# Gate logits of the next layer: one 128-column stationary block, or four of 32 columns

**Profiler page.** The page is one execution under the profiler, slowest core; times in us unless marked ns, Lnnn a source line. Parts: engine busy times, 40 slices in busy tenths (PEclk is TensorE's granted clock), DMA queues, the critical chain, the costliest instruction groups (busy, mean ns, idle before and its releaser), DMA issues.

```text
span 1475.1 us, 28936 instructions
## 1 busy us (share of the span) xinstructions
PE 1421.9 (96%) x10177; PEld 1321.9 (90%) x10178; DVE 846.8 (57%) x1758; ACT 539.2 (37%) x798; POOL 189.9 (13%) x169
## 2 busy tenths in 40 slices
PE   7999999999996999999999999998999999999996
PEld 7999999999996889999989889987988889989995
DVE  6767787787786445545566646436355355254432
ACT  3445455454553324424244424223133133133210
POOL 1001101101124310010101011013011111110100
PEclk9989999999997999999999999998999999999998
DMA  3354234234324423424323415116144243135111
GB/s 106 103 165 130 77 118 141 84 111 141 88 62 153 131 93 108 143 54 143 125 100 121 143 45 158 29 44 223 43 155 158 92 172 99 57 137 168 57 31 35
DMA packets 128184, 160.14 MB, mean 109 GB/s; under 512 B 54028, under 2 KB 101132, under 8 KB 119952
## 3 DMA queue, kind: packets, MB, share of 16 engines
q1 hardware_dynamic: 116560, 126.11, 27.9%
q0 software_dynamic: 11440, 33.25, 6.0%
q10 hardware_dynamic: 144, 0.28, 0.1%
HBM read 120.95 MB, written 43.70 MB: 112 GB/s over the span
## 4 chain that ended last, share of the span: by engine, by line
PE 91%; DVE 3%; DMA 2%; issue 1%; SPq 1%; POOL 1%; ACT 1%; DVEq 0%; POOLq 0%; ACTq 0%
PE ps L1278 10%; PE ps L1280 9%; PE ps L1279 9%; PE ps L1292 9%; PE ps L1293 9%; PE ps L1294 9%; PE ps L1184 8%; PE ps L1158 7%; PE ps L1130 3%; PE ps L1131 2%; PE ps L1132 2%; PE ps L1256 2%; PE ps L1144 2%; PE ps L1189 1%; PE ps L1249 1%
## 5 line engine op out<-in xcount | busy, mean ns | idle before, releaser
L1278 PE MATMUL ps<-xT_hi,w_hi 128*128 128x256 f32 x1184 | 342.6, 289 | 13.8 <-DVE xT_lo L1011 13.2
L1280 PE MATMUL ps<-xT_lo,w_hi 128*128 128x256 f32 x1184 | 337.4, 285 | 0.0
L1279 PE MATMUL ps<-xT_hi,w_lo 128*128 128x256 f32 x1184 | 337.2, 285 | 0.0
L654 ACT ACTIVATE hT_hi<-ps 128x512 fp32r<-128x512 f32 x148 | 88.4, 598 | 519.3 <-PE ps L1280 519.3
L1023 DVE SCALAR_TENSOR_TENSOR hT_lo<-ps,hT_hi 128x512 fp32r<-128x512 f32 x148 | 102.1, 690 | 274.1 <-ACT hT_hi L654 274.1
L1278 PEld LDWEIGHTS ps<-xT_hi,w_hi 128*128 128x128 f32 x1184 | 229.4, 194 | 18.3 <-issue 11.9
L1292 PE MATMUL ps<-w_hi,hT_hi 128*128 128x512 f32 x592 | 232.4, 393 | 0.0
L1293 PE MATMUL ps<-w_lo,hT_hi 128*128 128x512 f32 x592 | 230.7, 390 | 0.0
L1294 PE MATMUL ps<-w_hi,hT_lo 128*128 128x512 f32 x592 | 230.3, 389 | 0.0
L1279 PEld LDWEIGHTS ps<-xT_hi,w_lo 128*128 128x128 f32 x1184 | 229.4, 194 | 0.9
L1280 PEld LDWEIGHTS ps<-xT_lo,w_hi 128*128 128x128 f32 x1184 | 229.2, 194 | 0.0
(11 more groups left out here) (185 smaller groups left out, 2099.8 us busy)
## 6 DMA issues: line engine op xcount, KB each, us to landing
w_raw<-w SPq DMA_DIRECT2D x64, 1024.0 KB, 6.6
qk<-qk_in SPq DMA_DIRECT2D x64, 320.0 KB, 4.0
xs<-routed SPq DMA_DIRECT2D x156, 128.0 KB, 3.1
vv<-v_in SPq DMA_DIRECT2D x32, 256.0 KB, 3.3
routed<-nobody_row SPq DMA_DIRECT2D x20, 264.0 KB, 3.5
v_last<-v_last_in SPq DMA_DIRECT2D x32, 64.0 KB, 2.8
xs<-routed SPq DMA_DIRECT2D x24, 64.0 KB, 3.3
out<-ys,id_i POOLq DMA_INDIRECT x44
```

What stands on the lines that cost most here:

```text
L1278: t_.matmul(o, hi[:, k, cols], xT_hi[:, k, 0:w * P], start=(k == 0), stop=False)
L1279: t_.matmul(o, lo[:, k, cols], xT_hi[:, k, 0:w * P], start=False, stop=False)
L1280: last = t_.matmul(o, hi[:, k, cols], xT_lo[:, k, 0:w * P], start=False, stop=(k == KT - 1))
```

**Timings so far.**

- time, median of 3 runs: 1468.37 us
- time of the profiled execution: 1476.76 us
- its span: 1475.1 us
- TensorE products busy: 1421.9 us (96%)
- TensorE weight loads busy: 1321.9 us (90%)
- VectorE busy: 846.8 us (57%)
- ScalarE busy: 539.2 us (37%)
- GpSimd busy: 189.9 us (13%)
- chain that ended last: PE 91%, DVE 3%, DMA 2%
- L1256 in that chain: 2%

**Task.**

```python
def _moe2_ref(x, w_gate, w1, w2):
    logits = x @ w_gate                      # 4608 x 512 by 512 x 8
    expert_idx = np.argmax(logits, axis=1)
    ...
    for e in range(E):
        xe = x[expert_idx == e]
        h = np.maximum(xe @ w1[e], 0.0)      # 512 -> 1024
        ye = h @ w2[e]                       # 1024 -> 512
        out[mask] = gate_w[mask, None] * ye
```

**Modification.** The stationary operand of each logits product, 128 tokens of `yT`, is cut into four blocks of 32 tokens. Each block is multiplied with the same eight columns of `wg2` and writes the 32 PSUM partitions of its tokens, which places it in one of four column groups of the array. The sums over `k` and all else stay as they are; `ps_L` holds the same numbers afterwards.

```diff
                     pe.wait_ge(s_yTsb, u * 2)
                     for t in range(2):
                         for k in range(KT):
-                            last = t_.matmul(ps_L[:, t, :], yT[:, t, k, :], wg2[:, k, :], start=(k == 0), stop=(k == KT - 1))
+                            for c in range(0, P, Q):
+                                last = t_.matmul(ps_L[c:c + Q, t, :], yT[:, t, k, c:c + Q], wg2[:, k, :],
+                                                 start=(k == 0), stop=(k == KT - 1))
                     last.then_inc(s_L, 1)
```

**Predicted.** TensorE was taken to bound the first expert layer, with logits costing 21 x 1.68 = 35 us. 64 passes of 26 ns kept 1.67 us a unit, plus 0 to 5 us likeliest; forecast 1467 us, from 1443 to 1484 us.

**After the run.** New time over old: 0.991, so faster.

With the four column groups the kernel took 1455.98 us (median of 4 runs, 1453.04 to 1457.38), against 1468.38 us before (1466.02 to 1472.62): a ratio of 0.991, 95% interval 0.9882 to 0.9937, so 12.4 us less.

What follows compares the result with a forecast made beforehand.

Steps and rivals of the forecast that it cites:

- likeliest case: Logits of the first expert layer: 64 passes of 26 ns take 1.67 us a unit, plus 0 to 5 us; same 0.38.
- TensorE bounds the layer: First expert layer: TensorE busy 480 of 486 us; next layer's logits in its chain, 1.68 us a unit, 35 us in all.
- The shortest pairs in the trace before: Load and product pairs of the ranks, starting 22 to 30 ns apart, cited beside 26 ns for a 32-column pass.
- The gain by overlap: Logits: four groups together take 26 to 40 ns, a unit 0.4 to 0.6 us; kernel loses 23 to 27 us; faster 0.37.
- half of the overlap: Logits of the first expert layer: half the gain from groups loading and multiplying at the same time, about 1456 us.
- A few tenths of a microsecond a unit for entering and leaving the groups: Around each unit's logits: cost of the smaller groups, within the likeliest case of plus 0 to 5 us.
- The slower end: Logits: each narrow pass has a 42 ns floor, a unit takes 2.7 us, kernel 21 us more, 1490 us; slower 0.25.

**Why the prediction was right in its range and wrong in its likeliest case.**

The main cause: four column groups of TensorE load and multiply at the same time. The logits of a unit (up to 256 rows of one expert) hold TensorE for 0.65 us instead of 1.68 us, on the path of all 21 units of the first expert layer, and the kernel falls from 1468.38 to 1455.98 us. With the same 64 narrow passes put in an order in which neighbouring products share a column group, a unit's logits took 1.42 us and the kernel 1470.54 us: the gain was gone. Even in that order the groups overlap where one ends and the next begins. Inside a group the loads started 26 to 32 ns apart, so that 64 passes without overlap would take some 1.9 us, an estimate. By it, narrow passes in themselves save nothing, and the whole gain is overlap.

That order also lets neighbouring products add into the same sums in PSUM, and no run takes this apart from the column group. The price follows the width, though: 128 tokens took 105 ns in one block, 64 ns in two groups and 40 ns in four.

The measured time lay in the range because the range took in the case of overlap, to which the prediction gave 0.37; its likeliest time, 1467 us, was 11 us too high.

- **TensorE bounds the layer, and every microsecond of the logits counts: right.** Intervals between the logits of full units fell from 25.28 to 24.35 us. VectorE's wait for the logits fell from 10.4 to 3.2 us, and nothing in the sum needs it.
- **Likeliest case, 64 passes of 26 ns one behind the other take 1.67 us, so nothing is won (1467 us): wrong.** This is the step that failed. It took the load of a quarter of the columns as a quarter of the time, and then added the four quarters up. The first half was nearly right: inside a single group the passes started 26 to 32 ns apart. The sum was wrong: four passes of different groups took 40 ns together, not 4 x 26 = 105 ns. The shortest pairs in the trace before (22 to 30 ns) were bf16 passes over all 128 columns, one behind the other, and so they said nothing of groups side by side.
- **The gain by overlap, named as the other case (four passes in 26 to 40 ns, 0.4 to 0.6 us a unit, about 1444 us): right in the mechanism and nearly in the block, too high in the total.** 0.65 us a unit instead of 1.68 us is 21.6 us for 21 units. The switch to the narrow groups and back took 0.1 us a unit, which leaves 21 x 0.93 = 19.5 us. A single wait at a change of expert, with slow products behind it, took 4.3 us, the wait at the start of the second layer was 1.5 us longer (6.6 against 5.1 us), and one interval late in the layer lost 0.75 us that was not followed up. 19.5 - 4.3 - 1.5 - 0.75 = 13 us, against 13.4 us between the traces of the layer and 12.4 us between the medians. That "half of the overlap" would have given 1456 us too was a coincidence: the overlap was nearly whole, and part of it was given back.
- **A few tenths of a microsecond a unit for entering and leaving the groups: too high.** It was 0.1 us, with four groups in either order (1.03 us saved in the block, 0.93 us in the interval; 0.26 and 0.16 us in the other order) and with two groups (0.65 and 0.54 us).
- **The slower end, a floor of 42 ns a pass (1490 us, itself above the range's end of 1484 us): did not come.** No floor near it exists: 64 passes took 10 ns each on average, and 26 to 32 ns inside a single group.
- **What the prediction did not see: the longer code.** The change adds 96 instructions to the code of each unit. At the first change of expert TensorE then waited 2.69 us for nothing that the profile names, while a block of instructions landed, and its next products ran at a granted clock of 0.50; 4.3 us in all. The wait came again (2.55 us) when only the order of the narrow passes was changed. It was absent when the units of 128 rows, which don't run there, went back to short code (24.35 us for the interval), absent when only those units were lengthened in the kernel before (25.27 us), and absent with two groups of 64 tokens, 32 instructions more a unit (24.74 us). It came (2.38 us) when the kernel before got 96 instructions that nothing needs in every unit. So it comes with longer code and not with column groups. The fall of the clock is no fixed part of it: behind the waits of 2.55 and 2.38 us the clock stayed at 1.00, and they cost 2.8 and 2.6 us. Which boundary in the code decides was not settled. In the three runs with the wait a second block of instructions came 3.1 to 3.4 us behind the first at the jump, and its transfer began within 0.5 us of TensorE's stop; in the runs without it, the next block came 7.8 to 11.4 us behind.

The Trainium skill (Runtime: NRT & Kernel Launch, Instruction fetch mechanics) says that code comes in blocks of 16 KiB, and that a taken branch to a block that is not loaded must wait for its fetch. The block that lands inside the wait agrees, in the kernel with the change and in the one with unneeded instructions. In the kernel with the change no such block is loaded again from 620 to 970 us, and no such wait comes at the later changes of expert.

The Trainium skill (TensorEngine Tiling (Array Packing), Instruction Overhead) gives a matmul an overhead of about 60 cycles; by that figure 64 passes one behind the other at 2.4 GHz would take 64 x 25 ns = 1.6 us, an estimate from that page, and next to nothing would be won. Inside a single group the trace is near it (26 to 32 ns from load to load). In four groups the measurement differs and decides: 10 ns a pass, with eight moving columns. What the same page of the Trainium skill says under Key Properties, that different tiles can load weights and multiply in parallel, agrees with it.

**What to carry to other kernels.**

Where a product with few moving columns is paced by its weight load, cut the stationary side into column groups and let neighbouring products go to different groups: here, with fp32 operands and eight moving columns, 128 tokens went from 105 to 40 ns, and in the other order only to 89 ns (1.42 us / 16). A time taken from whole-array passes says nothing about groups that can run side by side, so a sum of narrow passes needs both prices, in series and overlapped. And count the instructions that such a cut adds inside a kernel that jumps: a single wait that came with the longer code, and slow products behind it, cost a fifth of the gain here (4.3 of 19.5 us).

**What the runs showed of the hardware beside that.**

TensorE's clock can fall behind a stretch in which the trace shows no gap. In the kernel before with 48 products that nothing reads behind the logits of every unit, each product of 128x8 bf16 at 25 ns, the granted clock fell at their end or right behind them in 11 of the 21 units, while the trace shows TensorE busy throughout; busy time by stretch in that run:

```profile
562.57:563.80 1.23, 1.23 (x50) 1.23 (x47) 1.16 (x5) 1.23 (x1) 0.00 (x0) 1.00 0.00 0
563.80:568.00 4.20, 4.20 (x24) 4.20 (x24) 3.54 (x9) 0.47 (x1) 0.00 (x0) 0.59 0.00 0
568.00:575.00 7.00, 7.00 (x37) 5.65 (x37) 5.79 (x12) 5.36 (x6) 0.00 (x0) 1.00 0.01 1
```

The stretch of the 48 products has a clock of 1.00, the next 4.2 us have 0.59, a mean of the two levels (1.2 and 2.4 GHz), and then it is 1.00 again. Full units with such a fall mostly have an interval of 27.98 us and units without 26.48 us, 1.5 us a time. Eleven falls make some 16 us of the 44.9 us by which that kernel was slower than the kernel before (1465.19 us); the 48 products themselves are 25 us and the wait at the change of expert is 2.6 us. The forecast had left the falls out. With the same 48 products in the two units of 128 rows alone, these cost 1.2 us a unit and as much again behind them, with a clock of 0.59 over 4.2 us both times. Why the clock fell behind some units and not behind others stays open. Behind the 0.65 us of the 64 narrow passes of one unit the clock stayed at 1.00, and it was 1.00 from 550.1 to 972 us as a whole:

```profile
607.06:607.71 0.65, 0.65 (x65) 0.63 (x65) 0.65 (x1) 0.62 (x2) 0.00 (x0) 1.00 0.00 0
607.71:611.00 3.29, 3.29 (x26) 3.25 (x27) 3.09 (x10) 2.91 (x3) 0.00 (x0) 1.00 0.00 0
```
